# The gate's ratio product moved from GpSimd to VectorE in a fused linear attention and two-MLP kernel

## Chip, cores and metric

The kernel runs on one core of a Trainium2 chip. The metric is the device time of one execution in microseconds; the lower the better. The engines are named as the profile names them: PE is TensorE, DVE VectorE, ACT ScalarE, POOL GpSimd, SP SyncE, which here only issues the transfers.

## What is computed

A decayed linear attention over 4 batches, 8 heads, 768 steps and a head width of 48, and behind it two networks, each of which takes 3072 tokens from 384 to 2048 features and back. Cut to what matters:

```
for t in range(S):
    state = alpha[:, :, t, :, None] * state + einsum('bhd,bhe->bhde', k[:, :, t], v[:, :, t])
    y[:, :, t] = einsum('bhd,bhde->bhe', q[:, :, t], state)
x = y as tokens x 384
h = x @ w_in;   g = h * tanh(log1p(exp(min(h, 20))));   x = g @ w_out       # first network
h = maximum(x @ w2_in, 0);   out = (h * h) @ w2_out                         # second network
```

The kernel computes the first network's gate without a tanh. With E = exp(min(h, 20)), tanh(log1p(E)) is u / (u + 2) with u = E (E + 2). That ratio, u times the inverse of u + 2, is what the change moves.

## The kernel before

**Staging.** The attention goes in 24 chunks of 128 tokens. The first network works on 7 tiles of tokens, of 256, 256 and then 512 columns, the second on 6 tiles of 512. Each tile is 16 iterations `m`, one for each block of 128 of the 2048 features; `it` counts iterations through both networks, 0 to 207, and 112 (`IT2`) is the first of the second network. The chunks of the attention run between the iterations of the first network, one every five iterations at first and one every four later, until iteration 95 or so; the last tile of the first network (iterations 96 to 111) has none.

**Precision.** Every matmul operand is held as a rounded high part and a rest (`_hi`, `_lo`), and a product is three matmuls. So the weights are split too, when they arrive: the high part by ACT or DVE (a copy that rounds), the rest by POOL, which subtracts (`split_weights`, L674). `win` and `wout` name the weights into and out of the 2048 features. In the first tile the first network's `wout` is split, in the last tile of the first network the second's `win`, one block an iteration, and in the first tile of the second network its `wout`.

**One iteration.** PE computes `up(it)` (nine matmuls into one of two PSUM banks, L349 to L351), pieces of the attention if any, and `down(it - 4)` (nine matmuls into three accumulators, L367). The 4 is `LAG`: the gate of an iteration has that many iterations to be made. The gate goes back and forth between ACT and DVE. In iteration `it` ACT runs

- `read_h(it)`, the PSUM result into `h` (L423),
- `log(it - 1)`, the logarithm of u + 2 (L434), into the single buffer `r`,
- `exponential(it)` (L428), in place in `e`,
- `split_g(it - 2)`, the rounded high part g_hi (L445),
- `invert(it - 1)`, exp of minus the logarithm (L439), which makes `r` the inverse,

and DVE, with the attention's work ahead of it and behind it,

- `clip(it)`, min(h, 20) (L566),
- `gate(it - 2)`, the ratio times h (L578),
- `numerator(it)`, u (L571),
- `split_g(it - 2)`, the rest g_lo (L588),
- then, where they are due, the cast of a block of weights (L609), the decay scan of a chunk (`att_decay`, L520) or a piece of the second network's input (`split_mid`, L596 and L598: a cast to x_hi and a subtraction to x_lo).

POOL runs `ratio(it)` (L679), u times `r`, in place in `e`, as soon as `invert(it)` has run, which is in ACT's iteration `it + 1`; in its own order the ratio stands between the rests of the weights.

**What sets the order.** Each engine has a program of its own, written out as a loop over `it`, and works strictly in its order; semaphores tie them. `r_ready` counts inverses, `t_ready` ratios: `gate` on DVE and the next `log` on ACT wait for it. `glo_ready` lets PE's `down` start. Three buffers each hold `h`, `e` and `g`. At the start of a tile's fifth iteration ACT copies the three accumulators of the tile before out of PSUM (`read_acc`, L456), and PE's first `down` of the tile waits for that. The SP queue issues the loads in a fixed order too: the fourth load of the second network's `win` waits for the rest of that `win`'s block 3 on POOL (as its staging buffer must be free), and the loads of the second network's input (`load_mid`, L237) stand behind it. DVE takes that input up in iterations 102, 104 and 106.

**The attention's DVE work**, for each chunk: two scans (L507, L520), the products kk and qq (L527, L530), `kept` (L539), the masks of two score banks in PSUM (L548, L549), the new state (L554) and the split of the chunk's result, x_lo (L559). PE's first matmul of tile 2 (iteration 32) needs the chunks up to 7.

Of the kernel before, what the change touches and what calls it, by code (L numbers as in the profile page):

```python
# [8 lines left out]
ALU = mybir.AluOpType  # L9
# [22 lines left out]
HSLOT, ESLOT, GSLOT, STAGES = 3, 3, 3, 3  # L32
# [3 lines left out]
IT2 = N1 * MT  # L36
# [16 lines left out]
def chunk_at(it, step):  # L53

    return BEGUN.get(it - step)


def build(nc, q, k, v, alpha, w1_in, w1_out, w2_in, w2_out, out):
    mid = nc.dram_tensor("mid_dram", [N2, P, KD, TILE], F32, kind="Internal").ap()
    with ExitStack() as ctx:  # L60
        def sb(name, shape, dt=F32):
            return ctx.enter_context(nc.sbuf_tensor(name, shape, dt))
# [4 lines left out]
        def sem(name):  # L67
            return ctx.enter_context(nc.semaphore(name))
# [9 lines left out]
        e = sb("e", [P, ESLOT, TILE])  # L78
        r = sb("r", [P, TILE])
# [63 lines left out]
        l_ready, r_ready, t_ready, g_ready = sem("l_ready"), sem("r_ready"), sem("t_ready"), sem("g_ready")  # L143
# [16 lines left out]
        def wait(eng, semaphore, value):  # L160

            if value > 0:
                eng.wait_ge(semaphore, value)
# [5 lines left out]
        def width(it):  # L169
            n = it // MT  # L170
            return (FIRST[n] if n < N1 else SECOND[n - N1]) * P
# [330 lines left out]
        def _(dve):  # L502
# [53 lines left out]
            def att_x(s):  # L556
                dve.wait_ge(xhi_ready, s + 1)
                cols = slice(s % RING * P, (s % RING + 1) * P)
                dve.tensor_tensor(x_lo[:, :, cols], x_new[:, s % 2, :, :], x_hi[:, :, cols].bitcast(F32),  # L559
                                  ALU.subtract).then_inc(xlo_ready, 1)  # L560
# [7 lines left out]
            def numerator(it):  # L568
                dve.wait_ge(e_ready, it + 1)
                ei = e[:, it % ESLOT, 0:width(it)]  # L570
                dve.scalar_tensor_tensor(ei, ei, 2.0, ei, ALU.add, ALU.mult).then_inc(u_ready, 1)  # L571

            def gate(it):
                wide = slice(0, width(it))
                hs, ei = h[:, it % HSLOT, wide], e[:, it % ESLOT, wide]
                if it < IT2:
                    dve.wait_ge(t_ready, it + 1)
                    dve.tensor_tensor(ei, ei, hs, ALU.mult).then_inc(g_ready, 1)  # L578
                else:
                    dve.wait_ge(h_ready, it + 1)  # L580
                    wait(dve, glo_ready, it - ESLOT + 1)
                    dve.tensor_tensor(ei, hs, hs, ALU.mult).then_inc(g_ready, 1)  # L582

            def split_g(it):
                dve.wait_ge(ghi_ready, it + 1)
                wait(dve, down_done, it - GSLOT + 1)
                wide = slice(0, width(it))
                dve.tensor_tensor(g_lo[:, it % GSLOT, wide], e[:, it % ESLOT, wide],  # L588
                                  g_hi[:, it % GSLOT, wide].bitcast(F32), ALU.subtract).then_inc(glo_ready, 1)
# [39 lines left out]
            for it in range(LAST):  # L629
                n, m = divmod(it, MT)  # L630
                if (s := chunk_at(it, X_AT)) is not None:
                    att_x(s)
                if (s := chunk_at(it, 5)) is not None:
                    att_state(s)
                if (s := chunk_at(it, 0)) is not None:
                    att_scan(s)
                if (s := chunk_at(it, 1)) is not None:
                    att_scale(s)
                if (s := chunk_at(it, 2)) is not None:
                    att_keep(s)  # L640
                if (s := chunk_at(it, 3)) is not None:
                    att_mask(s)
                if n < N1:
                    clip(it)
                if it >= 2:
                    gate(it - 2)
                if n < N1:
                    numerator(it)
                if it >= 2:
                    split_g(it - 2)  # L650
                if n == N1 - 1 and m > 0:
                    split_weights(2, m - 1)
                if it == IT2:
                    split_weights(2, MT - 1)
                if n == N1:
                    for w in wout_at(it):
                        split_weights(3, w)
                if (s := chunk_at(it, 0)) is not None:
                    att_decay(s)
                if n == 0:  # L660
                    for w in wout_at(it):
                        split_weights(1, w)
                if N1 - 1 <= n < N1 + N2 - 1 and m in (6, 8, 10):
                    split_mid(n - N1 + 1, (m - 6) // 2)
# [4 lines left out]
        @block.gpsimd  # L669
        def _(pool):  # L670
            def split_weights(use, m):
                pool.wait_ge(whi_ready[use % 2], use // 2 * MT + m + 1)
                src, hi, lo = w_slices(use, m)
                pool.tensor_tensor(lo, src, hi.bitcast(F32), ALU.subtract).then_inc(wlo_ready[use % 2], 1)  # L674

            def ratio(it):
                pool.wait_ge(r_ready, it + 1)
                ei = e[:, it % ESLOT, 0:width(it)]
                pool.tensor_tensor(ei, ei, r[:, 0:width(it)], ALU.mult).then_inc(t_ready, 1)  # L679

            pool.memset(f_first[:, :, :], 0.0)
            pool.memset(g_first[:, :, 0:P - 1], 0.0)
            pool.memset(g_first[:, :, P - 1:P], 1.0).then_inc(const_set, 1)
            pool.memset(two[:, :], 2.0)
            pool.memset(causal[:, :], 1.0)
            pool.memset(ident[:, :], 0.0).then_inc(blank_set, 1)
            pool.wait_ge(blank_set, 1)
            pool.affine_select(out=causal[:, :], in_=causal[:, :], compare_op=ALU.is_ge, fill=0.0,
                               base=0, pattern=[[1, P]], channel_multiplier=-1).then_inc(const_set, 1)
            pool.affine_select(out=ident[:, :], in_=ident[:, :], compare_op=ALU.not_equal, fill=1.0,  # L690
                               base=0, pattern=[[-1, P]], channel_multiplier=1).then_inc(const_set, 1)

            pool.memset(y[:, :], 0.0).then_inc(const_set, 1)
            for m in range(3 * MPC):
                split_weights(0, m)
            for it in range(IT2):
                n, m = divmod(it, MT)
                if it < MPC:
                    split_weights(0, 3 * MPC + it)
                if n == 0:  # L700
                    for w in wout_at(it):
                        split_weights(1, w)
                ratio(it)
                if n == N1 - 1 and m > 0:
                    split_weights(2, m - 1)
            split_weights(2, MT - 1)
            for m in range(MT):
                split_weights(3, m)
# [44 lines left out]
```

## Time and profile before

| | us |
|---|---|
| median of 3 runs | 953.81 (952.96 to 955.09) |
| the profiled execution, whole | 954.07 |
| its span, first to last instruction | 952.3 |
| PE busy in the span | 909.9 (96%) |
| DVE busy | 637.0 (67%) |
| ACT busy | 473.7 (50%) |
| POOL busy | 212.9 (22%), 135.8 of it in 112 ratios |

The 1.8 us between the span and the whole lie outside the instructions. A busy share says how long an engine had an instruction in hand, and that includes the time in which an instruction had started and could not go on. The shares are means over stages with different limits: DVE is busy for most of the first 560 us and for a third of what follows, POOL hardly works after 600 us. So a stage is to be read by itself: which engine has no gap in it, and for what the others wait. The granted clock is TensorE's, as a share of its full rate of 2.4 GHz.

### The profile page before, as it was taken

What the parts mean: (1) busy time and instruction counts of PE and PEld (TensorE: products, weight loads), DVE (VectorE), ACT (ScalarE), POOL (GpSimd) and SP (SyncE); (2) the same over time, 40 slices, a digit from 0 to 9 for tenths busy, and PEclk for the clock granted to TensorE, in tenths of its full rate; (3) what the DMA queues carried; (4) which work ended last, traced back from release to release, by engine and by line L of the source; (5) the groups of instructions that cost most, each with busy time, mean ns of one, the idle gap of its engine ahead of it and who ended that gap; (6) DMA issues with size and microseconds to landing.
All of it is one profiled execution on the core that took longest, in us unless ns stands there. A gap on an engine that the chain in (4) does not pass through costs nothing.

```text
span 952.3 us, 14501 instructions
## 1 busy us (share of the span) xinstructions
PE 909.9 (96%) x5340; PEld 759.4 (80%) x5340; DVE 637.0 (67%) x989; ACT 473.7 (50%) x904; POOL 212.9 (22%) x189
## 2 busy tenths in 40 slices
PE   6677998999999999999999999999999999999998
PEld 5577897888888888888877778888888888888886
DVE  6599897998999989999588976434234343243332
ACT  3554766766766766676675642232232322322322
POOL 4656232222222222222244553200000000000000
PEclk8788899999999999999999999999999999999999
DMA  8422321311221031120303121010010010000000
GB/s 283 140 88 89 101 64 56 100 54 58 90 84 51 18 118 59 55 86 9 108 1 132 56 80 66 1 67 0 1 67 1 1 67 1 34 1 1 34 1 34
DMA packets 37144, 56.07 MB, mean 59 GB/s; under 512 B 5200, under 2 KB 22352, under 8 KB 37072
## 3 DMA queue, kind: packets, MB, share of 16 engines
q1 hardware_dynamic: 37072, 55.13, 18.0%
q8 instruction: 42, 0.69, 0.3%
q14 instruction: 30, 0.25, 0.1%
HBM read 40.96 MB, written 9.44 MB: 53 GB/s over the span
## 4 chain that ended last, share of the span: by engine, by line
PE 78%; DVE 10%; issue 4%; ACT 3%; DMA 2%; SPq 2%; POOL 0%; DVEq 0%; ACTq 0%
PE acc_ps L367 36%; PE up_ps L349 12%; PE up_ps L350 12%; PE up_ps L351 12%; DVE e L578 2%; PE bank_a L307 2%; DVE e L566 2%; PE bank_a L330 2%; PE bank_a L324 2%; SPq L217 1%; ACT g_hi L445 1%; PE bank_t L312 1%; DVE kk L507 1%; PE bank_t L338 1%; DVE wout_hi L609 1%
## 5 line engine op out<-in xcount | busy, mean ns | idle before, releaser
L588 DVE TENSOR_TENSOR g_lo<-e,g_hi 128x512 fp32r<-128x512 f32 (+1 forms) x208 | 135.3, 651 | 236.9 <-ACT g_hi L445 236.6
L423 ACT ACTIVATE h<-up_ps 128x512 f32<-128x512 f32 (+1 forms) x208 | 117.0, 563 | 352.7 <-PE up_ps L351 352.6
L349 PE MATMUL up_ps<-x_hi,win_hi 128*128 128x512 f32 (+1 forms) x624 | 237.5, 381 | 14.3 <-DVE x_lo L559 14.3
L367 PE MATMUL acc_ps<-g_hi,wout_hi 128*128 128x512 f32 (+1 forms) x624 | 237.2, 380 | 11.4 <-DVE g_lo L588 8.6
L350 PE MATMUL up_ps<-x_lo,win_hi 128*128 128x512 f32 (+1 forms) x624 | 235.2, 377 | 0.0
L351 PE MATMUL up_ps<-x_hi,win_lo 128*128 128x512 f32 (+1 forms) x624 | 235.0, 377 | 0.0
L367 PE MATMUL acc_ps<-g_lo,wout_hi 128*128 128x512 f32 (+1 forms) x624 | 233.3, 374 | 0.0
L367 PE MATMUL acc_ps<-g_hi,wout_lo 128*128 128x512 f32 (+1 forms) x624 | 233.2, 374 | 0.0
L679 POOL TENSOR_TENSOR e<-e,r 128x512 f32<-128x512 f32 (+1 forms) x112 | 135.8, 1213 | 346.6 <-ACT r L439 346.6
L367 PEld LDWEIGHTS acc_ps<-g_hi,wout_hi 128*128 128x128 f32 x624 | 117.9, 189 | 38.2 <-issue 8.6
L349 PEld LDWEIGHTS up_ps<-x_hi,win_hi 128*128 128x128 f32 x624 | 119.7, 192 | 34.8 <-DVE x_lo L559 14.6
L351 PEld LDWEIGHTS up_ps<-x_hi,win_lo 128*128 128x128 f32 x624 | 119.8, 192 | 21.0
L350 PEld LDWEIGHTS up_ps<-x_lo,win_hi 128*128 128x128 f32 x624 | 119.8, 192 | 20.1
L367 PEld LDWEIGHTS acc_ps<-g_hi,wout_lo 128*128 128x128 f32 x624 | 117.9, 189 | 21.1
L367 PEld LDWEIGHTS acc_ps<-g_lo,wout_hi 128*128 128x128 f32 x624 | 118.0, 189 | 19.6
L445 ACT ACTIVATE g_hi<-e 128x512 fp32r<-128x512 f32 (+1 forms) x208 | 123.7, 595 | 11.7 <-DVE e L578 6.7
L428 ACT ACTIVATE e<-e 128x512 f32<-128x512 f32 (+1 forms) x112 | 63.5, 567 | 49.5 <-DVE e L566 49.3
L434 ACT ACTIVATE r<-e,two 128x512 f32<-128x512 f32 (+1 forms) x112 | 73.7, 658 | 25.8 <-POOL e L679 25.6
L571 DVE SCALAR_TENSOR_TENSOR e<-e 128x512 f32<-128x512 f32 (+1 forms) x112 | 69.8, 623 | 14.9 <-ACT e L428 5.4
L578 DVE TENSOR_TENSOR e<-e,h 128x512 f32<-128x512 f32 (+1 forms) x112 | 72.6, 648 | 0.0
L566 DVE TENSOR_SCALAR e<-h 128x512 f32<-128x512 f32 (+1 forms) x112 | 52.2, 466 | 27.8 <-ACT h L423 27.5
L582 DVE TENSOR_TENSOR e<-h 128x512 f32<-128x512 f32 x96 | 67.4, 702 | 0.0
(80 smaller groups left out, 856.3 us busy)
## 6 DMA issues: line engine op xcount, KB each, us to landing
att_in<-alpha SPq DMA_DIRECT2D x24, 258.5 KB, 3.0
att_in<-k SPq DMA_DIRECT2D x24, 256.0 KB, 3.0
att_in<-q SPq DMA_DIRECT2D x24, 256.0 KB, 3.6
stage<-w_in SPq DMA_DIRECT2D x8, 768.0 KB, 6.5
stage<-w_out SPq DMA_DIRECT2D x8, 768.0 KB, 4.9
att_in<-v SPq DMA_DIRECT2D x24, 192.0 KB, 2.4
x_new<-y SPq DMA_DIRECT2D x192, 24.0 KB, 1.9
att_in<-mid_dram SPq DMA_DIRECT2D x6, 768.0 KB, 6.0
```

Source lines behind the costliest of these rows:

```text
L349: pe.matmul(bank, win_hi[:, c, w], x_hi[:, c, cols], start=(c == 0), stop=False)
L350: pe.matmul(bank, win_hi[:, c, w], x_lo[:, c, cols], start=False, stop=False)
L351: last = pe.matmul(bank, win_lo[:, c, w], x_hi[:, c, cols], start=False, stop=(c == KD - 1))
L367: last = pe.matmul(acc_ps[c][:, wide], a, b, start=(m == 0 and i == 0), stop=(m == MT - 1 and i == 2))
L423: act.activation(h[:, it % HSLOT, wide], up_ps[it % 2][:, wide], func).then_inc(h_ready, 1)
L434: act.activation(r[:, wide], e[:, it % ESLOT, wide], ACT.Ln, bias=two[:, :]).then_inc(l_ready, 1)
L445: act.activation(g_hi[:, it % GSLOT, wide], e[:, it % ESLOT, wide], ACT.Copy).then_inc(ghi_ready, 1)
L566: dve.tensor_scalar(e[:, it % ESLOT, wide], h[:, it % HSLOT, wide], 20.0, None, ALU.min).then_inc(hm_ready, 1)
L571: dve.scalar_tensor_tensor(ei, ei, 2.0, ei, ALU.add, ALU.mult).then_inc(u_ready, 1)
L578: dve.tensor_tensor(ei, ei, hs, ALU.mult).then_inc(g_ready, 1)
L588: dve.tensor_tensor(g_lo[:, it % GSLOT, wide], e[:, it % ESLOT, wide], g_hi[:, it % GSLOT, wide].bitcast(F32), ALU.subtract).then_inc(glo_ ...
L679: pool.tensor_tensor(ei, ei, r[:, 0:width(it)], ALU.mult).then_inc(t_ready, 1)
```

## The change

The ratio is taken out of POOL's program and put into DVE's. On DVE it is `ratio(it - 1)` in iteration `it`, for `it` from 1 to 112, right behind `split_g(it - 2)` and ahead of the casts of weights, the decay scan and the pieces of the second network's input. It waits for `r_ready` and counts up `t_ready`, as before; the operands and the form of the instruction (a product of two tensors, in place) are the same. POOL is left with the rests of the weights and its constants.

```diff
             def numerator(it):
...
+            def ratio(it):
+                dve.wait_ge(r_ready, it + 1)
+                ei = e[:, it % ESLOT, 0:width(it)]
+                dve.tensor_tensor(ei, ei, r[:, 0:width(it)], ALU.mult).then_inc(t_ready, 1)
+
             def gate(it):
...
                 if it >= 2:
                     split_g(it - 2)
+                if 0 < it <= IT2:
+                    ratio(it - 1)
                 if n == N1 - 1 and m > 0:
                     split_weights(2, m - 1)
...
-            def ratio(it):
-                pool.wait_ge(r_ready, it + 1)
-                ei = e[:, it % ESLOT, 0:width(it)]
-                pool.tensor_tensor(ei, ei, r[:, 0:width(it)], ALU.mult).then_inc(t_ready, 1)
-
...
                 if n == 0:
                     for w in wout_at(it):
                         split_weights(1, w)
-                ratio(it)
                 if n == N1 - 1 and m > 0:
                     split_weights(2, m - 1)
```

In the changed program the lines of DVE behind `numerator` stand five further down: the gate is L583, g_lo L593, the casts L614, the ratio L576; POOL's rests are L681.

On DVE, in the last tile of the first network, one iteration stood as follows before (clip, gate, numerator, g_lo, cast of a block of `win`):

```order
L566 TENSOR_SCALAR e<-h 128x512
L578 TENSOR_TENSOR e<-e,h 128x512
L571 SCALAR_TENSOR_TENSOR e<-e 128x512
L588 TENSOR_TENSOR g_lo<-e,g_hi 128x512
L609 CAST win_hi<-stage 128x3x128
```

and so it stands now:

```order
L566 TENSOR_SCALAR e<-h 128x512
L583 TENSOR_TENSOR e<-e,h 128x512
L571 SCALAR_TENSOR_TENSOR e<-e 128x512
L593 TENSOR_TENSOR g_lo<-e,g_hi 128x512
L576 TENSOR_TENSOR e<-e,r 128x512
L614 CAST win_hi<-stage 128x3x128
```

The ratio has come between g_lo and the cast; nothing else has changed places.

On DVE, in the first tile, an iteration with a block of `wout` and the attention's masks behind it, before:

```order
L571 SCALAR_TENSOR_TENSOR e<-e 128x256
L588 TENSOR_TENSOR g_lo<-e,g_hi 128x256
L609 CAST wout_hi<-stage 128x384
L548 TENSOR_TENSOR score<-bank_a,causal 128x512
L549 TENSOR_TENSOR score<-bank_b,causal 128x512
```

and now:

```order
L571 SCALAR_TENSOR_TENSOR e<-e 128x256
L593 TENSOR_TENSOR g_lo<-e,g_hi 128x256
L576 TENSOR_TENSOR e<-e,r 128x256
L614 CAST wout_hi<-stage 128x384
L548 TENSOR_TENSOR score<-bank_a,causal 128x512
L549 TENSOR_TENSOR score<-bank_b,causal 128x512
```

The cast, and with it all attention work behind it, has one product more ahead of it.

On POOL, from the second tile into the last tile of the first network, before (the count at a row's end says how many stand in a row):

```order
L679 TENSOR_TENSOR e<-e,r 128x256 x19
L679 TENSOR_TENSOR e<-e,r 128x512 x66
L674 TENSOR_TENSOR win_lo<-stage,win_hi 128x3x128
L679 TENSOR_TENSOR e<-e,r 128x512
L674 TENSOR_TENSOR win_lo<-stage,win_hi 128x3x128
```

and now, from the first tile to the end:

```order
L681 TENSOR_TENSOR wout_lo<-stage,wout_hi 128x384
L681 TENSOR_TENSOR win_lo<-stage,win_hi 128x3x128
L681 TENSOR_TENSOR wout_lo<-stage,wout_hi 128x384 x13
L681 TENSOR_TENSOR win_lo<-stage,win_hi 128x3x128 x16
L681 TENSOR_TENSOR wout_lo<-stage,wout_hi 128x384 x16
```

Each rest stood behind the ratio of its iteration, and now stands behind the rest before it; it waits for its cast alone.

## Rows read from the trace of the kernel before

**Rows 1.** Busy us (instructions) by stretch: PE, PEld, DVE, ACT, POOL; PE clock, DMA

```profile
40.00:100.00 60.00, 48.12 (x444) 45.27 (x442) 57.16 (x105) 33.21 (x87) 34.95 (x32) 0.86 0.28 87
152.00:480.00 328.00, 328.00 (x2207) 269.45 (x2207) 294.52 (x425) 224.26 (x400) 83.98 (x66) 1.00 0.22 66
```

**Rows 2.** Groups of DVE, 152 to 484 us: count | busy us, mean ns | idle before

```profile
L520 DVE TENSOR_TENSOR_SCAN qq<-att_in,f_first 128x512 f32<-128x512 f32 x15 | 34.4, 2293 | 0.0
```

**Rows 3.** Order of time on DVE, first tile: start us, duration us, instruction [idle before it]

```profile
51.40 1.22 DVE L520 TENSOR_TENSOR_SCAN qq<-att_in,f_first 128x512 f32<-128x512 f32 x1
...
60.18 0.42 DVE L588 TENSOR_TENSOR g_lo<-e,g_hi 128x256 fp32r<-128x256 f32 x1
60.52 0.35 DVE L609 CAST wout_hi<-stage 128x384 fp32r<-128x384 f32 x1
60.78 0.68 DVE L548 TENSOR_TENSOR score<-bank_a,causal 128x512 f32<-128x512 f32 x1
...
71.05 1.22 DVE L520 TENSOR_TENSOR_SCAN qq<-att_in,f_first 128x512 f32<-128x512 f32 x1
72.19 0.83 DVE L609 CAST wout_hi<-stage 128x384 fp32r<-128x384 f32 x1
```

**Rows 4.** Order of time on POOL, first tile

```profile
60.52 0.94 POOL L679 TENSOR_TENSOR e<-e,r 128x256 f32<-128x256 f32 x1 [1.59 <-ACT r L439]
...
71.06 1.74 POOL L679 TENSOR_TENSOR e<-e,r 128x256 f32<-128x256 f32 x1 [1.39 <-ACT r L439]
```

**Rows 5.** Order of time on DVE, last tile of the first network

```profile
480.83 0.43 DVE L566 TENSOR_SCALAR e<-h 128x512 f32<-128x512 f32 x1 [1.65 <-ACT h L423]
...
482.57 0.68 DVE L588 TENSOR_TENSOR g_lo<-e,g_hi 128x512 fp32r<-128x512 f32 x1
...
537.64 1.51 DVE L609 CAST win_hi<-stage 128x384 fp32r<-128x384 f32 x1
539.08 1.11 DVE L566 TENSOR_SCALAR e<-h 128x512 f32<-128x512 f32 x1
540.11 0.68 DVE L578 TENSOR_TENSOR e<-e,h 128x512 f32<-128x512 f32 x1
540.89 0.70 DVE L571 SCALAR_TENSOR_TENSOR e<-e 128x512 f32<-128x512 f32 x1
...
542.10 1.52 DVE L609 CAST win_hi<-stage 128x384 fp32r<-128x384 f32 x1
```

**Rows 6.** Order of time on POOL, last tile of the first network

```profile
501.83 1.07 POOL L674 TENSOR_TENSOR win_lo<-stage,win_hi 128x384 fp32r<-128x384 f32 x1
...
537.60 1.28 POOL L679 TENSOR_TENSOR e<-e,r 128x512 f32<-128x512 f32 x1 [2.15 <-ACT r L439]
538.83 1.07 POOL L674 TENSOR_TENSOR win_lo<-stage,win_hi 128x384 fp32r<-128x384 f32 x1
```

**Rows 7.** Order of time on ACT: reads of h, iterations 98, 99 and 117

```profile
484.28 0.60 ACT L423 ACTIVATE h<-up_ps 128x512 f32<-128x512 f32 x1 [1.23 <-PE up_ps L351]
...
488.36 0.60 ACT L423 ACTIVATE h<-up_ps 128x512 f32<-128x512 f32 x1 [1.23 <-PE up_ps L351]
...
570.30 0.60 ACT L423 ACTIVATE h<-up_ps 128x512 f32<-128x512 f32 x1 [3.53 <-PE up_ps L351]
```

**Rows 8.** Order of time on PE, 484 to 575 us: matmuls that waited

```profile
493.19 0.47 PE L367 MATMUL acc_ps<-g_hi,wout_hi 128*128 128x512 f32 x1 [0.80 <-ACT res L456]
...
523.34 0.50 PE L367 MATMUL acc_ps<-g_hi,wout_hi 128*128 128x512 f32 x1 [1.11 <-DVE g_lo L588]
...
565.90 0.47 PE L367 MATMUL acc_ps<-g_hi,wout_hi 128*128 128x512 f32 x1 [0.98 <-ACT res L456]
```

**Rows 9.** Order of time on SP's queue and DVE: the second network's first input

```profile
503.39 0.91 SPq L237 DMA_DIRECT2D att_in<-mid_dram  x2
...
509.81 0.43 DVE L596 CAST x_hi<-att_in 128x512 fp32r<-128x512 f32 x1 [3.19 <-DMA att_in<-mid_dram]
```

**Rows 10.** Groups of DVE, 97 to 152 us, columns as in rows 2

```profile
L527 DVE TENSOR_TENSOR kk<-att_in,kk 128x512 f32<-128x512 f32 x3 | 3.2, 1082 | 0.0
```

## The prediction

> **What bounds the kernel now.** I read the busy shares stretch by stretch first, then the waits of TensorE (PE), then the order of time on VectorE (DVE) and GpSimd (POOL) in the stretches in which PE loses time. The program falls into four parts. From 152 to 480 us PE is busy for all of 328 us at a granted clock of 1.00 (the upper level, 2.4 GHz), while DVE is busy for 294.52 [rows 1]; nothing that DVE or POOL saves there moves the end as long as DVE stays under PE's pace. From 570 us on no ratio is left and PE again runs without a gap. PE loses time in two places: in the first two tiles (33 to 152 us), where between 40 and 100 us DVE is busy for 57.16 of 60 us and PE for 48.12 [rows 1], and in the last tile of the first network (480 to 570 us). The second loss can be counted. ScalarE reads the PSUM result of iteration 98 at 484.28 and of 99 at 488.36, which is PE's own pace of 4.08 us; the result of 117 it reads at 570.30 [rows 7]. Nineteen steps took 86.02 us where 19 x 4.08 = 77.52 would do: 8.50 us are lost. PE's waits in that stretch are for g_lo of DVE (as at 523.34) and twice for ScalarE's copies of the accumulators [rows 8].
>
> **Why DVE is late there.** A DVE instruction that meets a POOL instruction waits until that one is over. In the last tile the cast of the weights starts at 537.64, 0.04 us behind a ratio on POOL of 1.28 us, and takes 1.51 [rows 5, 6]; a cast of as many elements that starts level with a ratio in the first tile takes 0.35 [rows 3, 4], so the ratio costs DVE 1.51 - 0.35 = 1.16 us in each such iteration. The weights' rest follows on POOL at 538.83 for 1.07 and makes the clip of 539.08 last 1.11, where the clip of 480.83, some iterations earlier, is one of 0.43: 0.68 more [rows 5, 6]. In the middle a scan takes 2.29 us in the mean [rows 2], and 1.22 where it starts first [rows 3].
>
> **The change, part by part.**
>
> *One instruction more on DVE, 112 times.* The ratio is a product of two SBUF operands in place, the same form as the gate, which takes 0.68 us at 512 columns [rows 5]; two such instructions and the cast behind them start 1.21 apart, so one costs 0.60 of DVE's time. At 256 columns the split takes 0.42 and the next starts 0.34 later [rows 3]. In sum 80 x 0.60 + 32 x 0.34 = 59 us more on DVE.
>
> *Its wait.* The ratio waits for the inverse, which ScalarE writes right behind g_hi. POOL, which waits for the same inverse, starts at 60.52, when DVE's instruction behind the split starts too, and at 537.60 against 537.64 [rows 3 to 6]. DVE will thus find the inverse ready; behind the waiting ratio stand the cast, the decay scan and the next clip, and I put this wait at nothing, with 0.1 us a time at worst. ScalarE's logarithm, which waits for the ratio, gets it sooner: 0.7 us on DVE for 1.3 on POOL.
>
> *Middle, 152 to 480 us: 0.* 66 ratios add 66 x 0.60 = 40 us to DVE. What goes is a stretch of 1.07 on each of 15 decay scans (16 us) [rows 2]; the other scan, kept and x_lo stand behind the split in the same way, about as often, so I estimate 4 x 15 x 0.9 = 54 us. DVE falls from 294.5 to about 280 of 328 us. The cover is PE's own work. Were nothing given back, DVE would need 334 and the cover would be gone.
>
> *Last tile: -7.25 us.* DVE's step there is cast 1.44, clip 1.03, gate 0.78, numerator and split 1.21: 4.46 from cast to cast, against PE's 4.08 [rows 5]. Without the ratio on POOL and with it on DVE this is 4.46 - 1.16 + 0.60 = 3.90, if the rest goes on costing 0.68. It now starts behind the clip and can hold the gate for up to its whole 1.07; then 0.2 more is lost, net of the gate's wait for the exponential, and the step is 4.1. The rests move as well: on POOL rest m no longer stands behind the ratio of its iteration, whose inverse comes one iteration later. Rest 3 ends at 502.90 now and releases the SP queue, which then issues the load of the second network's input at 503.39; it lands 6.4 later, and DVE has waited 3.19 us for it at 509.81 [rows 6, 9]. One iteration earlier (4 to 5 us) takes this wait away or leaves some tenths.
> PE does not feel DVE at once. The split of 482.57 ends at 483.25 and PE uses its tile when the next-but-one result is out, about 488.2: a lead of 4.9 us [rows 5, 7]. As a test of this picture: before, DVE fell behind by 13 x 0.38 = 4.9, by 3.2 for the load and by 1.1 for each of three pieces of the input (a cast of 0.43 [rows 9] and a split of 0.68), 11.4 in all; less the lead that is 6.5 of PE's time. Counted: 8.50 less 0.95 and 1.3 for the two waits for ScalarE, 6.25. After, the ordinary steps lie between -0.18 and +0.02 of PE's pace, and a piece of the input costs 0.9 to 2.0 with the rest beside it: 2.7 to 6.0 in all, against the lead of 4.9. So PE loses nothing, or at the upper end about 1 us. The wait for ScalarE at 493.19 (0.80, 0.95 with its restart) stays, as ScalarE's order is as before. Of that at 565.90 (0.98, about 1.3) I leave 0.3, as ScalarE was late there through DVE [rows 8]. Gain 8.50 - 0.95 - 0.3 = 7.25; bounds 4.5 (PE waits of 1 for DVE, both ScalarE waits whole, the load half a wait) and 8.5.
>
> *First two tiles: 0, from -2.5 to +3.* DVE carries the chain here, so each us on it counts. Five iterations go from the decay scan of 51.40 to that of 71.05: 19.65 us [rows 3]. In them four of DVE's instructions are lengthened by a ratio; the cast of 72.19 shows how: the scan comes first, the ratio of 71.06 waits and lasts 1.74, and the cast behind takes 0.83 for 0.35 [rows 3, 4]. At 0.35 to 0.48 each, 1.4 to 1.9 goes and 5 x 0.34 = 1.7 comes. The rests of the weights stay on POOL and hit as before; the one that starts beside the mask costs nothing, for the mask, which reads PSUM, takes 0.68 with POOL at work on a ratio too [rows 3, 4]. So about nothing changes over the first sixteen iterations. In the second sixteen 16 x 0.34 = 5.4 is added; given back are 3 x 0.41 on the kk product [rows 10] (1.08 in the mean, 0.67 alone by the form, as the mask's 0.68), by my estimate twice as much again on the scans, x_lo and clip, and the remainder falls into gaps in which DVE waited for PE or ScalarE. Lower end: the gaps swallow all of it and the logarithm's earlier start shows. Upper end: 10.9 added, some 8 given back, nothing hidden.
>
> The Trainium skill, page "Perfetto Trace Analysis", section "Optimizing Scalar/DVE Operations", advises moving work off a saturated DVE to Scalar or even GPSIMD, though it adds that DVE and GPSIMD share a read port, so that moving between those two might not help. The first half speaks against this change, which loads the engine that is 95% busy in the first tile; the trace bears out the second half (the cast of 1.51 beside POOL, 0.35 without). By the first half the result would be the second rival below.
>
> **Sum.** The profiled execution took 954.07 us, of which 952.3 are its span; the median of the runs is 953.81, 0.26 less. 954.07 + 0 - 7.25 + 0 = 946.8; I say 947.0.
>
> **Rivals.**
> *Half the gain.* The rests take the ratio's place: let loose earlier, each holds clip and gate in turn, and DVE's step is 4.25. Then 12 x 0.17 + 3 x 1.5 = 6.5 less the lead of 4.9 leaves 1.6 of waiting, both ScalarE waits stay (2.25) and the first two tiles lose 1: 954.07 - 8.50 + 1.6 + 2.25 + 1 = 950.4. For it: one POOL instruction can lengthen two of DVE's. Against: the rest is 1.07 long and can't take more than that.
> *Slower.* In the first two tiles nothing is given back, because the rests there start at once behind their casts and hit what the ratio hit; all 32 x 0.34 = 10.9 stays on the chain. 954.07 + 10.9 - 7.25 = 957.7. It decides from the point where less than 3.6 of the 10.9 comes back. For it: POOL has 16 rests in the first tile and PE waits for DVE there. Against: the second tile has no rests, and its kk product alone, 1.08 in the mean, gives back 1.2 [rows 10].
> *No change.* The last tile is held by something that the change doesn't touch: ScalarE's copies and the input's load end when they do now, and PE waits for them instead of for g_lo. About 953.5. Against: the load is released by POOL's rest 3 [rows 6, 9], which moves.
>
> **How the numbers follow.** Forecast 0.70, half the gain 0.14, slower 0.07, no change 0.09. The range runs from 954.07 - 8.5 - 2.5 = 943.1 to 951.9, which takes in the half gain and the forecast's upper bounds; no change and slower lie outside. About 0.2% (1.9 us) is what a measurement of this kernel can tell from no change: 951.9 to 955.7. The forecast and the half gain lie under it: 0.84 faster; 0.09 the same; 0.07 slower.
>
> **What would show it.** Right: the cast in the last tile at 0.35, ScalarE's reads there 4.08 apart but for one or two, DVE's wait for the second network's input gone, the middle's scans at 1.22 with PE still at 328 of 328, and iteration 32 starting within 2 us of where it did. Wrong: scans in the middle that stay at 2.3 (POOL was not the cause), a wait of DVE for the inverse before most ratios, or PE waiting for g_lo after 500 us as long as now.

## The result, and the profile after

The changed kernel takes 942.3 us in the median of 4 runs (941.21 to 943.11), the kernel before 953.7 on the same chip: a ratio of 0.9877, 95% interval [0.9864, 0.9889], or 11.4 us less. The forecast was 947.0 and the lower end of its range 943.1, so the kernel gained more than was foreseen. The profiled execution of after took 941.21 us, 12.86 less than that of before.

Where the 12.86 us lie can be read from one kind of row alone: ScalarE's read of PE's result, one for each iteration. The table sets the start of that read in both profiles side by side; a step of its last column is what the iterations between two rows gave.

| iteration | before | after | after earlier by |
|---|---|---|---|
| 0 | 33.41 | 33.22 | 0.19 |
| 5 | 51.23 | 50.21 | 1.02 |
| 16 | 97.48 | 95.18 | 2.30 |
| 19 | 107.86 | 104.14 | 3.72 |
| 31 | 147.79 | 143.80 | 3.99 |
| 32 | 152.00 | 146.44 | 5.56 |
| 99 | 488.36 | 482.81 | 5.55 |
| 117 | 570.30 | 557.42 | 12.88 |
| 207 | 937.73 | 924.86 | 12.87 |

The middle (32 to 99) gave nothing, the last tile of the first network 7.33, and the first two tiles 5.37, for which the prediction had put nothing. (The first read itself stands at 33.14 to 34.52 us in the profiles of all kernels of this document, whatever was changed, so whole times of single executions differ by up to 1.4 us for that alone; steps between reads do not carry it.) The rows of after, from ScalarE's order of time (those of before are its counterparts in [rows 7] for 99 and 117):

```profile
50.21 0.36 ACT L423 ACTIVATE h<-up_ps 128x256 f32<-128x256 f32 x1
...
95.18 0.36 ACT L423 ACTIVATE h<-up_ps 128x256 f32<-128x256 f32 x1
...
104.14 0.38 ACT L423 ACTIVATE h<-up_ps 128x256 f32<-128x256 f32 x1 [0.64 <-PE up_ps L351]
...
146.44 0.60 ACT L423 ACTIVATE h<-up_ps 128x512 f32<-128x512 f32 x1
...
482.81 0.60 ACT L423 ACTIVATE h<-up_ps 128x512 f32<-128x512 f32 x1 [1.00 <-PE up_ps L351]
...
557.42 0.60 ACT L423 ACTIVATE h<-up_ps 128x512 f32<-128x512 f32 x1 [3.00 <-PE up_ps L351]
```

The busy times by stretch, columns as in [rows 1]:

```profile
40.00:100.00 60.00, 49.97 (x480) 47.04 (x481) 57.50 (x125) 34.36 (x91) 20.05 (x17) 0.91 0.28 87
152.00:480.00 328.00, 328.00 (x2166) 269.05 (x2166) 274.96 (x491) 224.35 (x400) 1.02 (x1) 1.00 0.21 65
```

In the middle DVE runs 66 instructions more (491 for 425) and is busy for 19.6 us less, 274.96 for 294.52 [rows 1]; PE is at 328 of 328 in both. In the first tile DVE is as full as before (57.50 for 57.16), but the granted clock of the stretch is 0.91 instead of 0.86. The groups of DVE in the middle (columns as in [rows 2]) show why it is less busy with more work:

```profile
L576 DVE TENSOR_TENSOR e<-e,r 128x512 f32<-128x512 f32 x66 | 45.1, 684 | 0.0
...
L520 DVE TENSOR_TENSOR_SCAN qq<-att_in,f_first 128x512 f32<-128x512 f32 x14 | 17.1, 1218 | 0.0
```

The decay scan takes 1.22 where it took 2.29 [rows 2], and the ratio itself, 0.68, never waited: its idle time before is 0.0 here, and in the whole trace DVE sat idle before none of its 112 ratios. In the last tile one ordinary step of DVE now stands as follows (order of time on DVE), with the one POOL instruction beside it (order of time on POOL):

```profile
505.01 0.41 DVE L614 CAST win_hi<-stage 128x384 fp32r<-128x384 f32 x1
505.35 0.41 DVE L566 TENSOR_SCALAR e<-h 128x512 f32<-128x512 f32 x1
505.68 1.50 DVE L583 TENSOR_TENSOR e<-e,h 128x512 f32<-128x512 f32 x1
507.10 0.68 DVE L571 SCALAR_TENSOR_TENSOR e<-e 128x512 f32<-128x512 f32 x1
507.88 0.69 DVE L593 TENSOR_TENSOR g_lo<-e,g_hi 128x512 fp32r<-128x512 f32 x1
508.49 0.68 DVE L576 TENSOR_TENSOR e<-e,r 128x512 f32<-128x512 f32 x1
509.09 0.42 DVE L614 CAST win_hi<-stage 128x384 fp32r<-128x384 f32 x1
```

```profile
505.51 1.12 POOL L681 TENSOR_TENSOR win_lo<-stage,win_hi 128x384 fp32r<-128x384 f32 x1 [3.89 <-DVE win_hi L614]
```

From cast to cast it is 4.08 us, PE's own pace; before it was 4.46 [rows 5]. The cast is back at 0.41 from 1.51 [rows 5]. The rest of the weights now starts behind the cast, passes the clip and holds the gate: 1.50 for 0.68. The load of the second network's input is issued 10.33 us behind the read of iteration 99 (493.14 less 482.81), where it was 15.03 [rows 7, 9], and DVE takes the input up without a wait (SP's queue, then DVE):

```profile
493.14 0.90 SPq L237 DMA_DIRECT2D att_in<-mid_dram  x2
```

```profile
500.32 0.41 DVE L601 CAST x_hi<-att_in 128x512 fp32r<-128x512 f32 x1
```

PE's waits from 470 to 566 us, summed by what they were for: before 3.1 us in three waits for g_lo and 1.8 in two for ScalarE's copies, after one wait for a copy (us in total, times, longest):

```profile
PE acc_ps L367 <- ACT res L456: 0.9, 1, 0.9
```

### The profile page after: what moved, and what is told of

Its sections match the earlier page's. It is cut to its first block, busy times and chain, and to the rows that moved or that the text cites. A ratio compares the mean times of both kernels' runs of the same rounds, so it can differ in the third digit from the quotient of the medians.

```text
span 939.5 us, 14501 instructions
## 1 busy us (share of the span) xinstructions
PE 901.9 (96%) x5340; PEld 756.0 (80%) x5340; DVE 608.0 (65%) x1101; ACT 471.4 (50%) x904; POOL 78.3 (8%) x77
## 4 chain that ended last, share of the span: by engine, by line
PE 85%; DVE 7%; ACT 2%; SPq 2%; issue 1%; DMA 1%; ACTq 0%; DVEq 0%
PE acc_ps L367 39%; PE up_ps L349 13%; PE up_ps L351 13%; PE up_ps L350 13%; SPq L217 2%; PE bank_a L330 2%; PE bank_a L307 2%; PE bank_a L324 2%; PE bank_t L312 1%; DMA x_new<-y 1%; DVE e L583 1%; DVE e L566 1%; PE bank_t L338 1%; DVE kk L507 1%; ACT g_hi L445 1%
## 5 line engine op out<-in xcount | busy, mean ns | idle before, releaser
L593 DVE TENSOR_TENSOR g_lo<-e,g_hi 128x512 fp32r<-128x512 f32 (+1 forms) x208 | 134.7, 648 | 239.2 <-ACT g_hi L445 238.5
L445 ACT ACTIVATE g_hi<-e 128x512 fp32r<-128x512 f32 (+1 forms) x208 | 123.9, 596 | 13.3 <-DVE e L583 9.3
L566 DVE TENSOR_SCALAR e<-h 128x512 f32<-128x512 f32 (+1 forms) x112 | 46.9, 419 | 49.9 <-ACT h L423 49.9
L583 DVE TENSOR_TENSOR e<-e,h 128x512 f32<-128x512 f32 (+1 forms) x112 | 76.2, 681 | 0.0
L681 POOL TENSOR_TENSOR win_lo<-stage,win_hi 128x384 fp32r<-128x384 f32 x32 | 35.6, 1124 | 459.8 <-DVE win_hi L614 436.9
L576 DVE TENSOR_TENSOR e<-e,r 128x512 f32<-128x512 f32 (+1 forms) x112 | 68.1, 608 | 0.0
```

Of the source, the lines that this page charges most:

```text
L445: act.activation(g_hi[:, it % GSLOT, wide], e[:, it % ESLOT, wide], ACT.Copy).then_inc(ghi_ready, 1)
L576: dve.tensor_tensor(ei, ei, r[:, 0:width(it)], ALU.mult).then_inc(t_ready, 1)
```

## The experiments

The theory after the result had three parts: the last tile gives what was predicted; in the first tile DVE's queue itself got shorter; and TensorE's granted clock, which the prediction had left out, falls less. The rivals: that the middle gives something after all, that the load alone made the last tile's gain, and that the first two tiles' gain is one of the second tile.

**Which part of the program gives how much.** Six kernels keep the changed program but leave some ratios on POOL, where they stand as they stood before; they differ in one condition, the body of `on_pool`. On POOL the ratio stands where it stood, ahead of the last tile's rests:

```diff
+def on_pool(it):
+    return it < 2 * MT
...
-                if 0 < it <= IT2:
+                if 0 < it <= IT2 and not on_pool(it - 1):
                     ratio(it - 1)
...
+                if on_pool(it):
+                    ratio(it)
```

*First two tiles on POOL* (`it < 2 * MT`).

> The ratio of iterations 0 to 31 (the first two tiles) goes back to POOL, all others stay on DVE. Theory (the last tile gives 7.3 us, the first two tiles 5.5, the middle nothing, and they add): 954 - 7.3 = 946.5 us, iteration 32 read by ScalarE at 152.0 as before the change. Rival (what DVE saves in the middle tiles carries part of the gain, or the first two tiles' 5.5 us are lost again later): near 942.

Measured: 946.58, ratio to before 0.9928 [0.9911, 0.9945], against 953.56 in the same comparison. So the last tile with the middle gives 7.0 and the first two tiles the other 4.3.

*All but the first two tiles on POOL* (`it >= 2 * MT`).

> The ratio of iterations 0 to 31 by DVE, of all later ones by POOL as before the change. Theory: only the first two tiles' gain, 954 - 5.5 = 948.4 us, ScalarE's read of iteration 32 at 146.4, and the last tile slow as before (8.5 us lost). Rival (the gain of the first two tiles is not their own): near 954.

Measured: 950.0 (948.2 to 950.91), 0.996 [0.9947, 0.9973], 1.6 above what was expected of the median; its profiled execution took 948.52. It is the counterpart of the kernel above: the first two tiles alone, 3.6 in the median. Iterations 99 to 117 take 81.98 us in it, as in the kernel before (81.94; 74.61 after).

*The middle on POOL* (`2 * MT <= it < 6 * MT`).

> The ratio of iterations 32 to 95 (the middle tiles) by POOL, the others by DVE. Theory (TensorE sets the pace there and covers DVE either way): 942.3 us, no change from the changed kernel to within 0.5, scans of the middle at 2.3 us again. Rival (DVE's time in the middle counts): up to 3 us slower than the changed kernel.

Measured: 943.18, 0.9886 [0.9864, 0.9908], which can't be told from the changed kernel. From iteration 32 to 96 it takes 324.32 us, the changed kernel 324.12 and the kernel before 324.12. The middle gives nothing, whichever engine makes its ratios.

*The first five on POOL* (`it < 5`).

> The changed kernel with the ratios of iterations 0 to 4 back on POOL, all others on DVE. Theory (in iterations 2 to 4 POOL had two rests and a ratio for each iteration, back to back, and these held five DVE instructions in a row): ScalarE's reads of iterations 3 and 5 stand 8.76 us apart again instead of 8.11, iteration 5 is read at about 50.9 instead of 50.21, and the time is 942.3 + 0.8 = 943.1. Rival (the gain of the first iterations is one of the logarithm's earlier start and comes back later anyway): 8.4 between 3 and 5, and 942.3.

*The first tile on POOL* (`it < MT`).

> The ratios of the first tile (iterations 0 to 15) on POOL, all others on DVE. The queue of DVE in the first sixteen iterations is worth 2.3 us by my reading of the traces: 942.3 + 2.3 = 944.6, iteration 16 read at about 97.4. If the lower granted clock at 94 to 100 us comes from PE's waits at the end of the first tile, it is here too (iterations 16 to 19 in 10.1 to 10.4 us instead of 8.96) and the time is 945.9; if it comes with the ratios of the second tile, 8.96 and 944.6.

*The second tile on POOL* (`MT <= it < 2 * MT`).

> The ratios of the second tile (iterations 16 to 31) on POOL, all others on DVE: the other half. By the same reading 942.3 and iteration 16 at 95.2, as nothing of the 2.3 us lies in this tile; iterations 16 to 19 in 8.96 us if the clock goes with the first tile, 10.1 and a time of 943.6 if it goes with the second. The prediction's own rival, in which the second tile's 16 products on DVE cost 16 x 0.34 = 5.4 us that nothing gives back, would make this kernel faster than the changed one, down to 937.

Measured: 944.15 (0.9896 [0.9879, 0.9913]), 946.35 (0.9924 [0.9909, 0.994]) and 943.53 (0.9895 [0.9877, 0.9913]), with 953.6 for the kernel before. With the first tile on POOL 4.05 us of the gain are gone, which is all that the first two tiles gave; with the second tile on POOL the time lies 1.2 above the changed kernel's, within the intervals, and far from 937. So the gain is the first tile's, or nearly so, and the second tile's sixteen products on DVE cost nothing that shows. The reads of h tell the same with less noise. From iteration 0 to 16 six profiles with the first tile's ratios on POOL (before, two of these kernels and three more below) take 64.06 to 64.14 us, six with them on DVE 61.70 to 61.96; the one with five ratios on POOL takes 62.89. About 2.3 us (2.1 to 2.4) are thus DVE's queue in the first tile, and about half of that comes from five of its ratios.

Why five ratios weigh so much is seen in DVE's order of time at 43 us. Before:

```profile
43.24 1.24 DVE L578 TENSOR_TENSOR e<-e,h 128x256 f32<-128x256 f32 x1
44.40 1.23 DVE L571 SCALAR_TENSOR_TENSOR e<-e 128x256 f32<-128x256 f32 x1
45.56 0.95 DVE L588 TENSOR_TENSOR g_lo<-e,g_hi 128x256 fp32r<-128x256 f32 x1
46.43 1.16 DVE L609 CAST wout_hi<-stage 128x384 fp32r<-128x384 f32 x1
47.51 0.34 DVE L554 TENSOR_TENSOR state<-bank_t,kept 128x192 f32<-128x192 f32 x1
```

and POOL in the same place:

```profile
43.13 1.07 POOL L674 TENSOR_TENSOR win_lo<-stage,win_hi 128x384 fp32r<-128x384 f32 x1
44.16 1.20 POOL L674 TENSOR_TENSOR wout_lo<-stage,wout_hi 128x384 fp32r<-128x384 f32 x1
45.31 0.91 POOL L679 TENSOR_TENSOR e<-e,r 128x256 f32<-128x256 f32 x1
46.18 1.19 POOL L674 TENSOR_TENSOR win_lo<-stage,win_hi 128x384 fp32r<-128x384 f32 x1
```

After, DVE:

```profile
43.48 1.24 DVE L583 TENSOR_TENSOR e<-e,h 128x256 f32<-128x256 f32 x1
44.64 0.41 DVE L571 SCALAR_TENSOR_TENSOR e<-e 128x256 f32<-128x256 f32 x1
45.20 0.43 DVE L593 TENSOR_TENSOR g_lo<-e,g_hi 128x256 fp32r<-128x256 f32 x1 [0.15 <-ACT g_hi L445]
45.55 0.42 DVE L576 TENSOR_TENSOR e<-e,r 128x256 f32<-128x256 f32 x1
45.88 0.35 DVE L614 CAST wout_hi<-stage 128x384 fp32r<-128x384 f32 x1
46.15 0.35 DVE L554 TENSOR_TENSOR state<-bank_t,kept 128x192 f32<-128x192 f32 x1
```

and POOL:

```profile
43.37 1.07 POOL L681 TENSOR_TENSOR wout_lo<-stage,wout_hi 128x384 fp32r<-128x384 f32 x1
45.98 1.14 POOL L681 TENSOR_TENSOR win_lo<-stage,win_hi 128x384 fp32r<-128x384 f32 x1 [1.54 <-ACT win_hi L399]
```

Here a rest of `win`, a rest of `wout` and a ratio fall to each iteration, and before the change POOL runs them without a gap from 43.13 to 47.37. Each of DVE's four instructions from 43.24 on ends 0.22 to 0.29 us behind the end of the POOL instruction beside it. Without the ratios POOL has gaps, and three of the four are back at 0.35 to 0.43, while the gate is held as before. From the start of the gate to that of the state's product it is 2.67 us for 4.27, with one more product in between. With five ratios on POOL the long instructions of before return: its gate at 43.33 takes 1.23, then 1.24, 0.94 and 1.16. From iteration 11 to 16, where two rests each fall to iterations 12 and 13, the reads show 20.86 before and 20.01 after.

**The clock.** What is left of the first two tiles' gain stands at two places, iterations 16 to 19 and 31 to 32. TensorE's granted clock there (columns as in [rows 1], six-microsecond stretches) was, before:

```profile
94.00:100.00 6.00, 4.88 (x30) 4.36 (x30) 5.41 (x13) 3.57 (x11) 0.73 (x1) 0.50 0.44 142
...
148.00:154.00 6.00, 5.95 (x49) 4.52 (x51) 5.14 (x12) 3.53 (x10) 1.74 (x1) 0.72 0.24 88
```

and after, where iteration 32 stands 5.6 us earlier:

```profile
94.00:100.00 6.00, 5.37 (x61) 5.08 (x59) 5.55 (x16) 4.81 (x14) 0.00 (x0) 1.00 0.41 132
...
142.00:148.00 6.00, 3.93 (x37) 3.09 (x39) 4.40 (x9) 3.78 (x9) 0.00 (x0) 1.00 0.41 136
```

A clock of 0.50 is the lower of TensorE's two levels, 1.2 GHz, and 1.00 the upper, 2.4 GHz; a value between them is the mean of a stretch that had both. Ahead of the lower clock PE had stood still. The waits, from PE's order of time, of before and behind them of after:

```profile
93.09 0.36 PE L367 MATMUL acc_ps<-g_hi,wout_hi 128*128 128x256 f32 x1 [2.07 <-DVE g_lo L588]
...
95.93 0.58 PE L307 MATMUL bank_a<-qq,kk 48*128 48x128 f32 x1 [1.12 <-DVE qq L530]
...
148.05 0.53 PE L349 MATMUL up_ps<-x_hi,win_hi 128*128 128x512 f32 x1 [2.57 <-DVE x_lo L559]
```

```profile
91.06 0.36 PE L367 MATMUL acc_ps<-g_hi,wout_hi 128*128 128x256 f32 x1 [1.35 <-DVE g_lo L593]
...
93.62 0.37 PE L307 MATMUL bank_a<-qq,kk 48*128 48x128 f32 x1 [1.26 <-DVE qq L530]
...
144.07 0.50 PE L349 MATMUL up_ps<-x_hi,win_hi 128*128 128x512 f32 x1 [2.08 <-DVE x_lo L559]
```

From the first matmul of iteration 32 to ScalarE's read of its result it is 3.95 us before (148.05 to 152.00) and 2.37 after (144.07 to 146.44), for the same nine matmuls. Whether the clock makes that difference, and not DVE or ScalarE, was tried by giving PE something to do while it waits: matmuls into a PSUM bank that is free at that point, whose results nobody reads.

*Fillers ahead of iteration 32, in the kernel before.*

```diff
                 n, m = divmod(it, MT)
+                if it == 2 * MT:
+                    pe.wait_ge(h_ready, it - 1)
+                    for _ in range(18):
+                        pe.matmul(up_ps[0][:, 0:2 * P], win_hi[:, 0, 0:P], win_hi[:, 0, 0:2 * P], start=True, stop=True)
```

> The kernel before, with 18 matmuls of 256 columns whose result nobody reads, on TensorE between the last matmuls of iteration 31 and its wait for the input of iteration 32 (about 2.1 us of work in a wait of 2.6). Theory (the granted clock falls to its lower level while TensorE stands at 145 to 148 us, and the nine matmuls behind it then take 3.84 us instead of 2.0 to 2.3): the clock stays at the upper level, the nine matmuls take 2.3 us or less, 1.6 us faster than the kernel before, 952.2. Rival (those nine matmuls are slow for another reason, such as their operands): no change, 953.8, or some tenths slower.

Measured: 952.55, 0.9991 [0.9981, 1.0]; the interval does not exclude no change. In the trace the nine matmuls run from 148.97 to 151.23, 2.26 us for 3.84 before, the clock is 1.00 throughout, and from iteration 31 to 32 it is 2.64 us for 4.21.

*Fillers at both places, in the kernel before* (14 ahead of the `down` and 12 ahead of the scores in iteration 16, and the 18 above).

> The kernel before, with matmuls nobody reads in three of TensorE's waits of the first two tiles: 14 ahead of the accumulation at 93 us and 12 ahead of the scores at 96 us (iteration 16), 18 ahead of iteration 32. Theory (the granted clock falls there, and that costs 1.7 us at 93 to 102 us and 1.6 at 148): 953.6 - 3.3 = 950.3, granted clock 1.00 in both stretches. Rival (only the place at 148 us counts, as DVE sets the pace around 95): 952.2.

Measured: 951.21, 0.9977 [0.9968, 0.9985]: 2.4 us faster by matmuls that compute nothing. Iterations 16 to 19 take 8.85 us (10.38 before, 8.96 after), 31 to 32 take 2.64. Nothing on DVE, ScalarE or POOL was touched, so about 1.5 us at each place were the clock's. The windows of this kernel, with PE busy and the clock at the upper level:

```profile
95.00:101.00 6.00, 5.91 (x57) 5.59 (x57) 5.40 (x13) 3.57 (x10) 0.73 (x1) 1.00 0.47 142
146.00:152.00 6.00, 6.00 (x67) 5.02 (x67) 4.92 (x11) 3.42 (x9) 1.73 (x1) 1.00 0.40 132
```

*The same in the changed kernel* (fillers at its iterations 6, 11, 16 and 32).

> The changed kernel with such matmuls in its own waits: iteration 6 (12 ahead of the accumulation, 18 ahead of the scores), 11 (16), 16 (9 and 9) and 32 (16). Theory: the clock stays at the upper level at 90 to 104 and 140 to 154 us in each execution, which the changed kernel does by chance only, so the median comes to the lowest of its runs, 941.2, and the spread shrinks; the slow matmuls at 54 to 58 and 74 to 78 us go too, but DVE sets the pace there, so at most 1 us more: 940.2 to 941.2. Rival (the waits are DVE's, the clock hides in them): 942.3.

Measured: 941.73, 0.9881 [0.9867, 0.9894], no gain that can be told from the changed kernel's 942.3. The clock is 1.00 at both places in its trace (90 to 104 and 140 to 154 us), but the fillers brought new waits of PE on the score banks, 4.7 us in all, and iterations 19 to 31 take 40.41 for 39.66.

The clock does not fall each time. Over the profiles of all these kernels, iterations 16 to 19 take 10.10 to 11.29 us in the five that have the first tile's ratios on POOL and no filler there; with these ratios (or all but five) on DVE they take 8.96 or 8.97 in four and 9.82 in two. One of the two is the kernel with its second tile on POOL, the other that with its middle on POOL, and both have the changed kernel's first tile. In the first of them PE's waits ahead of that place are 1.35 and 1.26, as in the changed kernel, and yet:

```profile
94.00:100.00 6.00, 6.00 (x46) 5.78 (x45) 5.55 (x16) 4.93 (x14) 0.00 (x0) 0.72 0.42 132
```

Between 31 and 32, with no filler there, five profiles with one or both of the first two tiles on POOL show 3.60 to 4.21 four times and 2.66 once, five with both on DVE (or all but five ratios) 2.63 to 2.66 four times and 3.97 once. The length of the wait ahead of iteration 32 does not sort these ten: the clock fell behind waits of 1.89, 1.90, 2.22, 2.29 and 2.57 us, and did not behind 1.66, 1.87, 1.96, 1.97 and 2.08. The mean granted clock is on record for every execution, traced or not: without fillers it is 0.981 in the mean for the kernels with the first tile's ratios on POOL (0.978 to 0.984) and 0.984 for those with these ratios, or all but five, on DVE (0.981 to 0.987). So the fall is rarer where the first tile's ratios are on DVE. That it is PE's shorter waits that make it rarer is likely but not shown, and what decides in a single execution is not settled.

**What moved the last tile.** Two parts of it, the ratio off DVE's way and the earlier load, were tried apart.

*The kernel before, with the rest ahead of the ratio on POOL*, so that the load is issued earlier while the ratio stays where it costs:

```diff
-                ratio(it)
                 if n == N1 - 1 and m > 0:
                     split_weights(2, m - 1)
+                ratio(it)
```

> The kernel before, all ratios on POOL, but in the last tile of the first network POOL makes the rest of a weights' block ahead of the ratio of its iteration instead of behind it. This moves the load of the second network's input one iteration earlier and leaves the port's cost (1.16 us an iteration) alone. Theory (DVE's lag of 11.4 us less the 3.2 of the load, against a lead of 4.9): 3.2 us of the last tile's 8.5 come back, 950.6. Rival A (the early load alone gives most of the last tile's gain): 947. Rival B (the load gives nothing, the ratio's hold on DVE is all): 953.8.

Measured: 952.14, 0.9988 [0.9979, 0.9997], half of what was expected. The load is issued at 499.69 (503.39 before [rows 9]) and DVE no longer waits for it, but iterations 99 to 117 take 80.43 us for 81.94. PE waits 2.1 us for g_lo in six waits and 2.5 for ScalarE's copies. But the edit did not only move the load. The earlier rest now meets the gate instead of the clip:

```profile
513.27 1.50 DVE L578 TENSOR_TENSOR e<-e,h 128x512 f32<-128x512 f32 x1
```

The gate is held for 0.82 (1.50 for 0.68), where the clip had been held for 0.68, and the ordinary step of DVE is 4.58 us for 4.46; the first of the waits for ScalarE is 1.65 for 0.80 [rows 8]. Thirteen such steps make an estimated 1.6 us of lag, and with the longer wait that is more than the 1.7 us missing from the expectation. So 1.5 is what the early load gave net of these losses, and what it gives alone is not measured here.

*The changed kernel, with the rests held back until the inverse is there*, as late as they were:

```diff
                 if n == N1 - 1 and m > 0:
+                    pool.wait_ge(r_ready, it + 1)
                     split_weights(2, m - 1)
```

> The changed kernel, with POOL's rests in the last tile made to wait for the inverse of their iteration, so that they come as late as before the change, and with them the load of the second network's input; the ratio stays on DVE. Theory (lag 3.2 for the load and about 1 for each of three pieces of the input, 6.2, against a lead of 4.9): about 1.3 us slower than the changed kernel, 943.6. Rival A (the early load carries the gain): 946 or more. Rival B (the load doesn't matter): 942.3.

Measured: 945.07 (944.95 to 945.2 but for the profiled execution, 942.53), 0.9915 [0.9899, 0.993]; 1.5 more than expected in the median. In the trace iterations 99 to 117 take 76.44 for 74.61, 1.83 more where 1.3 was expected, as the load is issued at 495.82, 13.3 us behind the read of iteration 99, and DVE waits 1.82 for it; 0.5 of the 1.83 are PE's for ScalarE's copies (1.4 in two waits for 0.9 in one). The rest now meets the ratio instead of the gate and holds that as long. DVE's order of time:

```profile
507.63 0.68 DVE L583 TENSOR_TENSOR e<-e,h 128x512 f32<-128x512 f32 x1
508.42 0.69 DVE L571 SCALAR_TENSOR_TENSOR e<-e 128x512 f32<-128x512 f32 x1
509.03 0.69 DVE L593 TENSOR_TENSOR g_lo<-e,g_hi 128x512 fp32r<-128x512 f32 x1
509.63 1.50 DVE L576 TENSOR_TENSOR e<-e,r 128x512 f32<-128x512 f32 x1
```

The step is 4.10 (506.97 to 511.07) for 4.08: the rest costs DVE 0.8 us, whichever product it meets.

## Why the prediction was wrong

**The failed step: the first two tiles, "0, from -2.5 to +3".** They gave 5.4 in the profiled executions and, in the medians, 4.1 to 4.3 (the two kernels with the first tile, or the first two, on POOL) or 3.6 (the kernel with all but these on POOL). Two things were missed in it.

The first is the sample. The sum for sixteen iterations was made from one stretch, 51.40 to 71.05 [rows 3], and for that stretch it was nearly right: between a loss of 0.3 and a gain of 0.2 in five iterations was worked out, and the same scans now stand 19.38 us apart for 19.65. But in that stretch one rest falls to an iteration and POOL has gaps. In iterations 0 to 3 and in 12 and 13 it is two, and "the rests of the weights stay on POOL and hit as before" does not hold where POOL has no gap: three POOL instructions in a row lengthened as many of DVE's, and leaving one out gave back 1.6 us net in the rows shown (2.67 for 4.27), against 0.27 in the whole sampled stretch. By the reads of h iterations 0 to 5 gave 0.83, 5 to 11 gave 0.44 and 11 to 16 gave 0.85. Over all profiles it is 2.1 to 2.4 us, just within the step's lower bound of 2.5.

The second is TensorE's clock, and it is what took the time out of the range. The prediction had the 0.86 of [rows 1] before it and used it for nothing: it took PE's matmuls as of a fixed length and DVE's gain as the only one. In the profiled execution the clock fell at neither of the two places, which is worth 1.4 us at iterations 16 to 19 and 1.6 at 32; in the medians it is some 1.8 (4.1 less 2.3). That the clock alone makes such a difference is shown by the fillers in the kernel before, which gained 2.4, and that it falls less often behind the changed first tile by the profiles and the mean granted clocks. That it fell at neither place in this one execution is partly luck: with the same first tile it fell in two of six profiles at 16, and with both tiles changed (or all but five ratios) in one of five at 32. With the queue's 2.3 alone the result would have been 954.07 - 7.33 - 2.3 = 944.4, inside the range.

**The second sixteen iterations** were given 5.4 us more on DVE, mostly given back. Over iterations 19 to 31 the profiles take 39.24 to 39.93 us with these ratios on POOL and 38.93 to 39.66 on DVE (fillers in the changed kernel aside), and the kernel with them on POOL is not faster: right. The rival "slower" fell with it, as all of the 5.4 came back and more than 3.6 of the 10.9.

**The last tile, -7.25**, measured -7.33 in the profiles and -7.0 in the medians: right, in steps too. The step fell to 4.08, the upper end of 3.90 to 4.1, with the gate held for 0.82 us and the cast at 0.41 rather than 0.35. A piece of the input took 5.03 from cast to cast (499.98 to 505.01), 0.95 over PE's pace, the lower end of 0.9 to 2.0; three of those are 2.9, less than the lead of 4.9, and PE did not wait for g_lo. How the 7.3 divide between the load and the shorter step stays open. By the prediction's lag and lead the load was expected to be worth 3.2 in the kernel before and 1.3 in the changed one; measured were 1.5, with steps that the edit made longer, and 1.8, of which 0.5 are ScalarE's. "Half the gain" fell too: the rests did take the ratio's place, but at 4.08 and not 4.25 a step.

**The middle, 0**: right, and DVE's 275 us was foreseen as about 280. **The wait for the inverse, nothing**: right, none of the 112 ratios waited. "No change" fell with the load, which moved by 4.7 us against iteration 99.

The Trainium skill, page "Perfetto Trace Analysis", section "Optimizing Scalar/DVE Operations", says in its first half that a saturated DVE may be relieved by GPSIMD; here the opposite, at the place where DVE is most saturated, was worth 4.05 us of the kernel for the first tile's ratios alone. Its second half, that the shared port may undo such a move, is what the rows show. The page "SBUF — State Buffer", section "SBUF: two separate sides", calls that port an exclusive lock held for a whole instruction; the four DVE instructions of 0.95 to 1.24 between POOL's at 43 to 47 us agree, each of which ends 0.22 to 0.29 us behind one of POOL's.

## What to carry to other kernels

An elementwise product that moves from POOL to DVE adds its own length there and takes away one hold on some DVE instruction, here 0.5 to 1.1 us (g_lo of 0.95 for 0.43, the cast of 1.51 for 0.41) for a product that costs 0.34 or 0.60: look not at the busy shares but at which DVE instruction stands beside each of POOL's, and first where POOL runs without gaps, because there each of its instructions lengthened one of DVE's. A sum over a stage must be made from each of its patterns (one rest an iteration, two, none), not from one stretch times its count. And where PE waits for two microseconds and its granted clock stands below 1.00 behind it, the price of the wait is the wait plus the slower matmuls that follow, here some 1.5 us at each place.

## What the runs showed of the hardware that was not expected

Matmuls into a free bank, 18 of 256 columns in 2.32 us, made the kernel before faster (951.21 with both fillers, 953.6 without): the nine 512-column matmuls behind them took 2.26 us instead of 3.84. Behind the same first tile the same stretch ran at either level of the clock in different executions: behind waits of 1.35 and 1.26 us the granted clock of 94 to 100 us was 1.00 in one and 0.72 in another. The Trainium skill, page "TensorE: Matmul & The Clock Gate", section "What's actually happening", says of the rise of the clock at a kernel's start that it comes after a different number of matmuls from run to run of one kernel. These traces show the like for a fall in the middle of one.

It stays open why single executions of kernels with the changed first tile lie 2.4 to 3 us apart (the one with five ratios on POOL: 941.71 in the profile, with the clock at 1.00 at both places, and 944.0 to 944.74 otherwise). Further falls of the clock are not borne out by its mean over the execution: it is 0.985 for 941.71 and for 944.0 and 944.3, and in the kernel with the late rests 0.984 for 942.53 and 0.986 for 945.2. The start of the first iteration varies by up to 1.4 us, which is not enough, and only the profiled executions have a trace.
